# Angle stage of a fused attention and two-block MLP kernel: 1/(2 pi) moved into the weights, rounding of the turned x moved to ScalarE, cosine parts rounded one step later

**Trace summary.** The page is one execution under the profiler, slowest core; times in us unless marked ns, Lnnn a source line. Parts: engine busy times, 40 slices in busy tenths (PEclk is TensorE's granted clock), DMA queues, the critical chain, the costliest instruction groups (busy, mean ns, idle before and its releaser), DMA issues.

```text
span 394.5 us, 6806 instructions
## 1 busy us (share of the span) xinstructions
PE 368.1 (93%) x2606; PEld 325.4 (82%) x2606; DVE 188.7 (48%) x461; ACT 136.9 (35%) x274; POOL 204.1 (52%) x168
## 2 busy tenths in 40 slices
PE   7497867988899999999999999999999999999996
PEld 3376646876699999999998888888888999998885
DVE  2799867799954411222113752420237646234222
ACT  1399958487980110300011112321236501111000
POOL 2789852498987760542445757752008387332100
PEclk9579989999999999999999999999999999999999
DMA  8979954233102300011001111232000010000222
GB/s 259 343 215 330 259 121 115 82 91 112 40 2 80 108 27 0 0 52 57 0 0 54 55 53 61 59 96 80 0 0 2 0 37 18 0 0 28 106 80 106
DMA packets 13307, 30.85 MB, mean 78 GB/s; under 512 B 1632, under 2 KB 2912, under 8 KB 13280
## 3 DMA queue, kind: packets, MB, share of 16 engines
q1 hardware_dynamic: 13280, 30.48, 25.7%
HBM read 27.33 MB, written 3.15 MB: 77 GB/s over the span
## 4 chain that ended last, share of the span: by engine, by line
PE 79%; DVE 11%; DMA 5%; issue 2%; POOL 1%; SPq 1%; ACT 1%; DVEq 0%; POOLq 0%
PE ps L906 75%; DMA vs<-v_win 3%; DMA vt<-v_t 2%; DVE probs L714 2%; PE ps L962 2%; DVE turns L801 1%; DVE wrh L674 1%; DVE xth L746 1%; DVE xtl L748 1%; DVE zr L814 1%; PE ps L943 1%; PE ps L925 1%; DVE x_nat L736 1%; POOL vtree L450 1%; SPq L343 1%
## 5 line engine op out<-in xcount | busy, mean ns | idle before, releaser
L825 DVE TENSOR_TENSOR resid<-resid,ps 128x384 f32<-128x384 f32 x32 | 17.7, 552 | 60.5 <-PE ps L906 60.5
L559 ACT ACTIVATE probs<-probs,negmax 128x120 f32<-128x120 f32 x96 | 30.2, 390 | 14.4 <-DVE negmax L714 14.4
L539 POOL TENSOR_TENSOR vnl<-vraw,vnh x12 | 16.9, 1444 | 34.2 <-ACT vnh L661 34.2
L906 PE MATMUL ps<-wrh,zl 128*128 128x384 f32 (+1 forms) x96 | 32.1, 334 | 0.0
L906 PE MATMUL ps<-wsh,vnl 128*128 128x384 f32 (+1 forms) x96 | 32.1, 334 | 0.0
L906 PE MATMUL ps<-wrh,zh 128*128 128x384 f32 (+1 forms) x96 | 32.1, 334 | 0.0
L906 PE MATMUL ps<-wsh,vnh 128*128 128x384 f32 (+1 forms) x96 | 32.1, 334 | 0.0
L906 PE MATMUL ps<-wrl,zh 128*128 128x384 f32 (+1 forms) x96 | 32.1, 334 | 0.0
L906 PE MATMUL ps<-wsl,vnh 128*128 128x384 f32 (+1 forms) x96 | 32.1, 334 | 0.0
L906 PE MATMUL ps<-wih,zh 128*128 x96 | 32.1, 334 | 0.0
L906 PE MATMUL ps<-wil,zh 128*128 x96 | 32.1, 334 | 0.0
(11 more groups left out here) (118 smaller groups left out, 1036.8 us busy)
## 6 DMA issues: line engine op xcount, KB each, us to landing
vs<-v_win SPq DMA_DIRECT2D x8, 585.0 KB, 7.6
kt<-k_t SPq DMA_DIRECT2D x8, 400.0 KB, 6.5
qs<-q_t SPq DMA_DIRECT2D x8, 384.0 KB, 6.2
vt<-v_t SPq DMA_DIRECT2D x8, 384.0 KB, 6.6
out<-resid SPq DMA_DIRECT2D x12, 256.0 KB, 2.0
raw<-w_tokr SPq DMA_DIRECT2D x8, 288.0 KB, 2.8
raw<-w_toki SPq DMA_DIRECT2D x6, 384.0 KB, 3.1
raw<-w_sg SPq DMA_DIRECT2D x8, 288.0 KB, 2.9
```

The source lines that it names most:

```text
L539: pool.tensor_tensor(rows(vnl[b], j, DM), rows(vraw[b], j, DM), rows(vnh[b], j, DM).bitcast(F32), ALU.subtract).then_inc(vnl_done, 1)
L559: last = act.activation(p, p, ACT.Exp, bias=negmax[s][:, j:j + 1], scale=-1.0)
L825: dve.tensor_tensor(resid_tile(k, c), resid_tile(k, c), ps[:, 4 + k, 0:CH], ALU.add).then_inc(mix_used, 1)
L906: last = pe.matmul(dst, a, b, start=n == 0, stop=n == len(every) - 1)
```

**Old kernel.**

| what | us |
|---|---|
| median of 3 runs | 394.19 |
| the profiled execution's own time | 396.28 |
| its span | 394.5 |
| PE busy | 368.1 (93%) |
| DVE, ACT, POOL busy | 188.7, 136.9, 204.1 |
| DVE `xth` cast (L746) at 93.97 us | 0.67 |
| DVE `wrh` cast (L674) at 92.30 us | 1.15 |
| ACT, from one `zh` (L624, 101.94 us) to the next (105.19 us), no idle between | 3.25 |
| first mixing product of the second half (`mix(0, 0, 1)`) waits for | all eight token pieces and all `zl` of one batch |

**Task.**

```python
x = attention(q, k, v)              # local window plus block summaries, (2, 768, 512)
theta = x @ w_theta                 # the angle stage computes from here ...
cos_t, sin_t = np.cos(theta), np.sin(theta)
zr = x * cos_t
zi = x * sin_t                      # ... to here
yr = np.einsum('ts,bsd->btd', w_tok_r, zr)
yi = np.einsum('ts,bsd->btd', w_tok_i, zi)
u = x + yr + yi
...                                 # channel product, second block
```

**Modification.**

- The two parts of `w_theta` are scaled by 1/(2 pi) when ScalarE rounds them: each of the 8 pieces of 256 columns now takes two ScalarE activations, one that rounds into `wth` and one that scales `raw` in place. The scaling of theta in PSUM (L607) is gone, and VectorE reads theta as it comes from TensorE.
- ScalarE rounds the turned x into `xth` (before: VectorE).
- ScalarE rounds the cosine part `zh` of tile n-4 at the head of step n (before: tile n-3 at its end); GpSimd's `zl` moves with it, and there is one more step.
- Token pieces are taken in steps 0 to 3 and 10 to 13 instead of 0 to 7, and the first mixing products wait for four of them instead of all.

```diff
+WR_AT = (0, 1, 2, 3, 10, 11, 12, 13)
+INV_TURN = float(1.0 / (2 * np.pi))
-            for n in range(NT + 3):
+            for n in range(NT + 4):
 # GpSimd, angle_step
-                if not is_later(n, JOBS_WR):
-                    lo("wr", n, J_WR + n, s)
+                if n in WR_AT:
+                    lo("wr", WR_AT.index(n), J_WR + WR_AT.index(n), WR_AT.index(n) % 2)
 ...
-                if is_tile(n - 3):
-                    pool.wait_ge(zrh_done, n - 2)
-                    pool.tensor_tensor(rows(zl, n - 3, DM), zr[1 - s][:, :],
+                if is_tile(n - 4):
+                    pool.wait_ge(zrh_done, n - 3)
+                    pool.tensor_tensor(rows(zl, n - 4, DM), zr[s][:, :],
 # ScalarE
+            def round_x(t, s):
+                act.wait_ge(xt_done, t + 1)
+                if t >= 2:
+                    act.wait_ge(theta_done, t - 1)
+                act.activation(by_k(xth[s][:, :]), turned_x(s), ACT.Copy).then_inc(xth_done, 1)
 # hi of the angle weights
-                    last = act.activation(high[:, ds(first, cols)], raw[s][:, at_raw:at_raw + cols], ACT.Copy)
-                last.then_inc(angle_w_hi, 1)
+                    act.activation(high[:, ds(first, cols)], raw[s][:, at_raw:at_raw + cols], ACT.Copy,
+                                   scale=INV_TURN)
+                    act.activation(raw[s][:, at_raw:at_raw + cols], raw[s][:, at_raw:at_raw + cols], ACT.Copy,
+                                   scale=INV_TURN).then_inc(angle_w_hi, 1)
 # pair_step, last pair, ahead of evacuate_turned(pair, 1)
+                else:
+                    round_x(0, 0)
+                    round_x(1, 1)
 # angle_step
-                if is_tile(n - 1):
-                    act.wait_ge(theta_done, n)
-                    act.activation(angle_bank(1 - s), angle_bank(1 - s), ACT.Copy, scale=1.0 / (2 * np.pi)
-                                   ).then_inc(scaled_done, 1)
+                if is_tile(n - 4):
+                    act.wait_ge(zr_done, n - 3)
+                    act.activation(rows(zh, n - 4, DM), zr[s][:, :], ACT.Copy).then_inc(zrh_done, 1)
                 if is_tile(n + 1) and is_later(n, 1):
-                    x_turned(n + 1, 1 - s)
+                    round_x(n + 1, 1 - s)
 ...  # sine, absolute value, cosine of tile n - 2
-                if is_tile(n - 3):
-                    act.wait_ge(zr_done, n - 2)
-                    act.activation(rows(zh, n - 3, DM), zr[1 - s][:, :], ACT.Copy).then_inc(zrh_done, 1)
+                if is_tile(n + 1) and is_later(n, 1):
+                    x_turned(n + 1, 1 - s)
 # VectorE
-                dve.tensor_copy(by_k(xth[s][:, :]), turned_x(s)).then_inc(xth_done, 1)
 ...
-                    dve.wait_ge(scaled_done, n)
+                    dve.wait_ge(theta_done, n)
 ...
-                if not is_later(n, JOBS_WR):
-                    hi("wr", n, J_WR + n, s, (J_WR + n) // 2)
+                if n in WR_AT:
+                    j = WR_AT.index(n)
+                    hi("wr", j, J_WR + j, j % 2, (J_WR + j) // 2)
 # TensorE, ahead of the mixing products
-                        pe.wait_ge(w_lo, J_WI)
+                        pe.wait_ge(w_lo, J_WI if b else J_WR + JOBS_WR // 2)
                         pe.wait_ge(zrl_done, (b + 1) * TPB)
 ...
                         mix(part, b, 0)
+                        pe.wait_ge(w_lo, J_WI)
                         mix(part, b, 1)
 ...
-            pe.wait_ge(scaled_done, NT)
+            pe.wait_ge(rest_done, NT)
```

More of the change, by code:

```diff
@@ L196, in build @@
         rest_done = sem("rest_done")
-        scaled_done = sem("scaled_done")
         abs_done = sem("abs_done")
@@ L501, in angle_step @@
                                        ALU.mult).then_inc(zi_done, 1)
-                if is_tile(n - 3):
-                    pool.wait_ge(zrh_done, n - 2)
-                    pool.tensor_tensor(rows(zl, n - 3, DM), zr[1 - s][:, :],
-                                       rows(zh, n - 3, DM).bitcast(F32), ALU.subtract
+                if is_tile(n - 4):
+                    pool.wait_ge(zrh_done, n - 3)
+                    pool.tensor_tensor(rows(zl, n - 4, DM), zr[s][:, :],
+                                       rows(zh, n - 4, DM).bitcast(F32), ALU.subtract
                                        ).then_inc(zrl_done, 1)
@@ L741, in split_x @@
             def split_x(t, s):
-                dve.wait_ge(xt_done, t + 1)
-                if not (isinstance(t, int) and t < 2):
-                    dve.wait_ge(theta_done, t - 1)
-                dve.tensor_copy(by_k(xth[s][:, :]), turned_x(s)).then_inc(xth_done, 1)
                 dve.wait_ge(xth_done, t + 1)
```

**Effect.** New time over old: 1.0129, so slower.

The changed kernel is slower: 401.34 us, median of 4 runs (399.35 to 402.59), against 395.28 us of the kernel before in the same comparison. The ratio is 1.0129, 95% interval 1.0082 to 1.0176.

A forecast was written before the change was run, and what follows sets the result against it. The prediction took VectorE to hold TensorE back in the angle stage. Minus 4.8 (stage), plus 1 (scaled copies), plus 2.7 (GpSimd's tail) made about minus 1 us: 393.0 us, range 389.3 to 396.0.

The forecast's parts named there:

- What bounds the kernel, and what can be won: Angle stage: TensorE idles 0.90 us per tile for VectorE's `ang`; of 43.2 us about 5 us can be won.
- ScalarE keeps six operations a tile, 3.25 us, so the stage should run at about 3.25 us a tile: Angle stage: with work taken off VectorE, ScalarE's six operations set the pace; minus 4.5 to 5 us.
- The tail: Third and fourth mixing group: GpSimd's late token pieces delay `zl` and the cosine product of tile 11; plus 2.5 to 3 us.
- The eight scaled copies, plus 1 us: ScalarE, before the stage and in the last pairs: copies of `raw`, about 0.31 us each; plus about 1 us.
- The strongest way to the other side: GpSimd's tail does not hold TensorE, as its pieces overlap better; whole stage gain arrives: 389.5 us; no own chance given.
- the same two terms: Prediction's sum: the angle stage's gain, minus 4.8 us, and GpSimd's tail at the mixing groups, plus 2.7 us.

**Why the prediction was wrong.**

The forecast was 393.0 us, about 1 us faster; measured is 1.3% slower. Main cause: the angle stage, which was to win 4.5 to 5 us, won 0.77 us (43.24 to 42.47), because a circle of dependencies between ScalarE and VectorE took the place of VectorE's full load; and behind it TensorE lost 4.18 us waiting and 1.7 us at half clock. Minus 0.8, plus 4.2, plus 1.7 is plus 5.1 us; the traces show plus 5.3. Against the forecast's sum of minus 4.8, plus 1, plus 2.7, the angle stage gave 4.0 us less, TensorE's wait cost 1.5 us more, the clock 1.7 us that stood in no term, and 1 us for added copies did not show.

- **What bounds the kernel, and what can be won: right.** The prediction said that VectorE holds TensorE back and that about 5 us can be won. With ScalarE's rounding of x moved ahead of its rounding of `zr`, the stage took 38.14 us, 5.1 us less than before.
- **"ScalarE keeps six operations a tile, 3.25 us, so the stage should run at about 3.25 us a tile": this step failed.** It compared each engine's sum of work, took the largest, and put the waits between the engines at nothing. The steps took 3.79 us. The change put `zh` at the head of ScalarE's step, in front of `xth`. `zh` waits for `zr`, the last operation of VectorE's step; VectorE's next step begins with `xtl`, which waits for `xth`. So two operations of one engine and four of the other run strictly in turn: 0.53 + 0.62 on ScalarE and 2.64 on VectorE are the 3.79 us of a step (from each start to the next, hand-over included), and the rest of ScalarE's work fits beside: ScalarE idles 0.45 us and VectorE 1.18 us in each step. Swapping the two operations on ScalarE, with nothing else changed, brought the step to 3.22 us. (Of the token pieces it said that VectorE loses them in steps 4 to 9; before the change they stood in steps 0 to 7, so only steps 4 to 7 lose one.)
- **The tail: right mechanism, too small.** The prediction said that GpSimd's late token pieces, ahead of `zl` in each step, would hold the `zr` buffers and cost TensorE 2.5 to 3 us in the third and fourth mixing group (a group is the 18 products that fill one bank). Its own two times for that product, wanted 15.5 us after theta of tile 9 and got after 18.7, give 3.2. It cost 4.18 us in the third alone. Two terms were too small. The first late piece reached GpSimd 5.1 us after TensorE was done with tile 9 (101.85 to 106.94 us), not 2: VectorE casts it only behind `xtl`, `turns` and `ang` of its step, and `xtl` waits for ScalarE's `xth`. And a GpSimd step took 4.1 us, not 3.9. The circle is not what made the wait: with x rounded first the piece came after 3.9 us instead of 5.1, but TensorE's own last tiles came earlier by as much, and the wait was 4.17 us. That the buffers are the link is shown: with four `zr` buffers the wait fell to 1.66 us with the pieces in place, and with the pieces back in steps 0 to 7 it was gone.
- **The clock: left out.** After a wait of 4.18 us the granted clock was 0.50 for at least 3.2 us and the third mixing group took 4.80 us instead of 3.12. (An estimate: 0.7 of these 1.7 us would have been a second wait at full clock, as the fourth group's cosine product came at 123.88 us.) After a wait of 1.66 us, with four `zr` buffers, it stayed at 1.00.
- **The eight scaled copies, plus 1 us: not seen.** They take their 0.31 us each, and the last stands on the chain ahead of the stage, but the first angle product came at 67.01 us against 67.48. That alone says little, as it lay between 65.2 and 71.1 us in five kernels with the same copies. In those five the measured ratios leave -0.2 to +1.1 us, 0.2 in the mean, for what lies ahead of the stage, each to within 1.3 to 1.9 us: 1 us is not seen, and not ruled out. No run took the copies out alone.
- **"The strongest way to the other side" was again a gain,** named as GpSimd not holding TensorE: 389.5 us, which also leaves out the 1 us of the copies (with it the same sum gives 390.4). The way that came true, a tail longer than the stage's gain, was built from the same two terms, but for neither was it asked how it could be worse.

The change does contain a gain: with x rounded first on ScalarE and four `zr` buffers the kernel took 392.92 us, 0.8% less than the kernel before (0.5 to 1.2%).

**What to carry to other kernels.**

When work is moved between engines, don't only compare the sums of the engines: follow the waits once around. If the last operation of one engine's step releases the first of the other's, and the other way round, the step can be the sum of the operations on the circle while both engines show idle time, as here; an operation that nobody waits for soon (here the rounding of `zr`) belongs behind the one that the other engine waits for. And work that is put late on an in-order engine delays everything behind it, so ask which buffer that engine frees, and who needs it.

**What the runs showed of the hardware.**

- VectorE's cast of a 128 x 576 token piece took 0.45 us while GpSimd stood idle and up to 1.49 us while GpSimd worked; GpSimd's `zl` beside such a cast took 1.50 us instead of 1.29. Two rows of the kernel with x rounded first and four `zr` buffers:

```profile
109.03 1.40 POOL L436 TENSOR_TENSOR wrl<-raw,wrh 128x576 fp32r<-128x576 f32 x1
109.26 1.49 DVE L685 CAST wrh<-raw 128x576 fp32r<-128x576 f32 x1 [2.01 <-DMA raw<-w_tokr]
```

The cast ended 0.32 us after the GpSimd operation that ran when it began; the other long casts, of 0.93 to 1.25 us, in the changed kernel ended 0.31 to 0.32 us after theirs. The Trainium skill, "SBUF — State Buffer", section "Who interferes with whom", says that a VectorE cast in a two-port mode and a GpSimd operation lock each other out of a shared port pair; these durations agree. No row shows the mode that the cast ran in. In this kernel a cast's price depends on what GpSimd does beside it: read at 1.15 us in the kernel before, it took 0.45 to 0.62 us in the same steps of the changed kernel with its pieces put back there.
- TensorE's granted clock stayed at 1.00 behind waits of 1.66 and 1.67 us; it was at 0.50 behind waits of 4.17 and 4.18 us, and the group behind them took 5.43 and 4.80 us instead of 3.12. In the first of these two (x rounded first) the clock had fallen before the wait was over, in the second it fell 0.8 us after its end: two waits of one length cost 2.3 and 1.7 us behind them. The Trainium skill, "TensorE: Matmul & The Clock Gate", section "What's actually happening", says that the clock is set by how busy the engine has been of late; the rows agree.
